# A reordered front of the second expert layer, and attention's last numerator tile on 64 columns per head

### What is the reference?

```python
def phi(x):                                   # attention
    proj = np.einsum('bhsd,df->bhsf', x, w_phi)
    proj = proj - np.max(np.abs(proj), axis=-1, keepdims=True)
    return np.concatenate([np.exp(proj), np.exp(-proj)], axis=-1)
q_p, k_p = (phi(q), phi(k))
kv = np.einsum('bhsf,bhsd->bhfd', k_p, v)
num = np.einsum('bhsf,bhfd->bhsd', q_p, kv)
den = np.einsum('bhsf,bhf->bhs', q_p, np.sum(k_p, axis=2))[..., None] + 1e-06
x = num / den                                 # 2304 tokens x 512
...
h = np.maximum(slot_input[e] @ w1[e], 0.0)    # moe: 8 experts, 4 slots each
slot_out[e] = h @ w2[e]
x = c @ slot_out                              # c: 2304 x 32, softmax by token
...
logits = x @ w_gate                           # moe2
logits = logits - logits.max()
P = np.exp(logits)
for _ in range(8):
    P /= P.sum(1, keepdims=True) + 1e-09
    P /= P.sum(0, keepdims=True) + 1e-09
    P *= N / E
for e in range(E):                            # 8 experts, F = 1024
    out += P[:, e:e + 1] * (np.maximum(x @ w1[e], 0.0) @ w2[e])
```

### What does the change do?

In attention, the fifth tile's product takes 64 columns per head instead of twice 32, and the two pairs of heads (r) go to the two halves of the bank's partitions; two heads lie side by side, and `divide` writes the quotients in two instructions. In the front of the second mixture the four `a_tile` follow one another, the gate's product moves to another bank and is split around the copying of a, and the logits, their maximum and the exponential move into steps 0 to 2 of the opening, with the Sinkhorn rounds three steps later (SINK_AT). The transposition of the first half of slot_out moves ahead of the last products of the first mixture. `first` makes five hidden tiles ahead of the opening (HELD) and the other three inside the first `second`. The low parts of expert 0's w2 are VectorE's for even tiles and GpSimd's for odd ones, with semaphores of their own. The warm-up transposes are counted out anew. The diff:

```diff
 FIRST_BANKS = [0, 1, 2, 5, 6, 0, 1, 2]
-POOL_FROM = 4
 HB = 3
 SINK = 8
+SINK_AT = 3
+GATE_COL = 480
+HELD = 5
 SLOT = F * 4
...
         w2_loaded = [sem("w2_loaded0"), sem("w2_loaded1")]
-        w2_hi, w2_split = sem("w2_hi"), sem("w2_split")
+        w2_hi, w2_split, w2_pool = sem("w2_hi"), sem("w2_split"), sem("w2_pool")
         acur_stored = sem("acur_stored")
...
                 for w in tiles:
-                    sp.wait_ge(w2_split, FT * e + w - 1)
+                    sp.wait_ge(w2_split, FT * e + w - 1 - FT // 2)
                     sp.dma_start(w2raw[:, w % 2, :], w2b_c[e, w]).then_inc(w2_loaded[w % 2], 16)
...
-            for w in range(POOL_FROM, FT):
+            for w in range(1, FT, 2):
                 pool.wait_ge(w2_hi, w + 1)
-                pool.wait_ge(w2_split, w)
-                G.tensor_tensor(w2hl[0][:, 1, w, :], w2first[:, w, :], w2hl[0][:, 0, w, :].bitcast(FP32), ALU.subtract).then_inc(w2_split, 1)
+                G.tensor_tensor(w2hl[0][:, 1, w, :], w2first[:, w, :], w2hl[0][:, 0, w, :].bitcast(FP32), ALU.subtract).then_inc(w2_pool, 1)
...
-            w2_first(0)
...
             def a_rounded(half):
...
             A(aq[:, :], ps[4][:, :F // 4], ACT.Copy).then_inc(aq_stored, 1)
-            w2_first(1)
+            w2_first(0)
             for g in range(4):
...
                         step = TPC * c + tt
+                        if first and j < NC and step == SINK_AT - 1:
+                            act.wait_ge(gmax_stored, 1)
+                            A(p_tok[:, :, :].rearrange("p t e -> p (t e)"), ps[3][:, :NT * E], ACT.Exp, bias=sm[:, 5:6]).then_inc(p_exp, 1)
                         p = (step - LATE_FROM - 1) // 2
...
+            w2_first(1)
             for ft in range(FT):
...
                     w2_first(ft + 1)
-            act.wait_ge(gmax_stored, 1)
-            A(p_tok[:, :, :].rearrange("p t e -> p (t e)"), ps[3][:, :NT * E], ACT.Exp, bias=sm[:, 5:6]).then_inc(p_exp, 1)
             pair(0, first=True)
...
                 n = NI * u + i
-                rows = slice(0, P) if i < BT else slice(64 * (b % 2), 64 * (b % 2) + 64)
+                heads = 4 if i < BT else 2
                 dve.wait_ge(num_ready, n + 1)
-                src = ps[6 + i % 2][rows, :4 * VW].rearrange("p (h c) -> p h c", h=4)
-                dd = den[rows, n % 2, :]
+                src = ps[6 + i % 2][:, :heads * VW].rearrange("p (h c) -> p h c", h=heads)
+                dd = den[:, n % 2, :heads]
                 V.tensor_scalar(dd.unsqueeze(2), src[:, :, DH:VW], 1e-6, None, ALU.add).then_inc(den_added, 1)
...
                 dve.wait_ge(den_inverted, n + 1)
-                dst = x_sb[rows, BT * b + i if i < BT else BT * B + b // 2, 256 * half:256 * half + 256]
-                V.tensor_tensor(dst.rearrange("p (h d) -> p h d", h=4), src[:, :, 0:DH],
-                                dd.unsqueeze(2).broadcast_to([rows.stop - rows.start, 4, DH]), ALU.mult).then_inc(divided, 1)
+                if i < BT:
+                    dst = x_sb[:, BT * b + i, 256 * half:256 * half + 256]
+                    V.tensor_tensor(dst.rearrange("p (h d) -> p h d", h=4), src[:, :, 0:DH], dd.unsqueeze(2).broadcast_to([P, 4, DH]), ALU.mult).then_inc(divided, 1)
+                    return
+                for r in range(2):
+                    rows, to = slice(LEFT * r, LEFT * r + LEFT), slice(LEFT * (b % 2), LEFT * (b % 2) + LEFT)
+                    dst = x_sb[to, BT * B + b // 2, 256 * half + P * r:256 * half + P * r + P]
+                    ins = V.tensor_tensor(dst.rearrange("p (h d) -> p h d", h=2), src[rows, :, 0:DH],
+                                          den[rows, n % 2, :2].unsqueeze(2).broadcast_to([LEFT, 2, DH]), ALU.mult)
+                ins.then_inc(divided, 1)
...
             V.tensor_copy(ct[:, 2048:N], ps[1][:, P:P + N - 2048]).then_inc(ct_dve, 1)
-            dve.wait_ge(chunk_used, 2 * CHUNKS)
-            V.tensor_copy(so[1][:, :], ps[5][:, :]).then_inc(so_dve, 1)
             link(V.memset(gbd[:, :, :], 0.0))
...
             V.tensor_copy(st_view(0), st_psum(0)).then_inc(st_dve, 1)
...
-            dve.wait_ge(gate_ready, 1)
-            for r in range(4):
-                ins = V.tensor_copy(gbd[NS * r:NS * r + NS, r, :], ps[2][NS * r:NS * r + NS, :E])
-            ins.then_inc(gate_stored, 1)
+            dve.wait_ge(chunk_used, 2 * CHUNKS)
+            V.tensor_copy(so[1][:, :], ps[5][:, :]).then_inc(so_dve, 1)
...
-            dve.wait_ge(lg2_ready, 1)
-            V.reduce_max(sm[:, 4:5], ps[3][:, :NT * E], AX.X).then_inc(gmax_found, 1)
-            dve.wait_ge(gmax_row, 1)
-            link(V.reduce_max(sm[0:1, 6:7], ps[3][0:1, 256:256 + P], AX.X))
-            V.tensor_scalar(sm[0:1, 7:8], sm[0:1, 6:7], -1.0, None, ALU.mult).then_inc(gmax_negated, 1)
-            for w in range(2):
-                w2_rest(0, w, w2first[:, w, :], w + 1)
+            def gate_copied():
+                dve.wait_ge(gate_ready, 1)
+                for r in range(4):
+                    ins = V.tensor_copy(gbd[NS * r:NS * r + NS, r, :], ps[3][NS * r:NS * r + NS, GATE_COL:GATE_COL + E])
+                ins.then_inc(gate_stored, 1)
...
+            def gate_maximum(step):
...
+                if step == 0:
+                    dve.wait_ge(lg2_ready, 1)
+                    V.reduce_max(sm[:, 4:5], ps[3][:, :NT * E], AX.X).then_inc(gmax_found, 1)
+                elif step == 1:
+                    dve.wait_ge(gmax_row, 1)
+                    link(V.reduce_max(sm[0:1, 6:7], ps[3][0:1, 256:256 + P], AX.X))
+                    V.tensor_scalar(sm[0:1, 7:8], sm[0:1, 6:7], -1.0, None, ALU.mult).then_inc(gmax_negated, 1)
+                elif step == 2:
+                    dve.wait_ge(gmax_spread, 1)
+                    V.tensor_copy(sm[:, 5:6], ps[3][:, 400:401]).then_inc(gmax_stored, 1)
...
+            w2_rest(0, 0, w2first[:, 0, :], 1)
             for g in range(4):
...
                         if opening:
-                            if 0 < step <= SINK:
-                                columns_even(step - 1)
-                            if step < SINK:
+                            gate_maximum(step)
+                            if 0 < step - SINK_AT <= SINK:
+                                columns_even(step - SINK_AT - 1)
+                            if step == SINK_AT:
+                                dve.wait_ge(p_exp, 1)
+                            if 0 <= step - SINK_AT < SINK:
                                 rows_even()
...
-            dve.wait_ge(gmax_spread, 1)
-            V.tensor_copy(sm[:, 5:6], ps[3][:, 400:401]).then_inc(gmax_stored, 1)
             for ft in range(FT):
                 hidden(0, 0, [ft])
-                if 0 < ft < POOL_FROM - 1:
+                if ft % 2 == 1 and ft < FT - 1:
                     w2_rest(0, ft + 1, w2first[:, ft + 1, :], ft + 2)
-            dve.wait_ge(p_exp, 1)
+            gate_copied()
             pair(0, first=True)
...
                     pe.wait_ge(divided, n)
-                width, row0 = (64, 0) if i < BT else (32, 64 * (u // 2 % 2))
+                if i == BT:
+                    for hh in range(2):
+                        for c in range(2):
+                            for r in range(2):
+                                col = UN * r + 2 * P * i + LEFT * hh
+                                ins = M(ps[6 + i % 2][LEFT * r:LEFT * r + LEFT, VW * hh:VW * (hh + 1)], qp[:, c, col:col + LEFT],
+                                        kv_sb[u % 2][:, r, c, VW * hh:VW * (hh + 1)], start=(c == 0), stop=(c == 1))
+                    ins.then_inc(num_ready, 1)
+                    return
                 for h in range(4):
...
                     for c in range(2):
-                        for w in range(0, 2 * width, width):
-                            col = UN * r + 2 * P * i + 2 * width * hh + w
-                            ins = M(ps[6 + i % 2][row0 + w:row0 + w + width, VW * h:VW * (h + 1)], qp[:, c, col:col + width],
+                        for w in range(0, P, 64):
+                            col = UN * r + 2 * P * i + P * hh + w
+                            ins = M(ps[6 + i % 2][w:w + 64, VW * h:VW * (h + 1)], qp[:, c, col:col + 64],
                                     kv_sb[u % 2][:, r, c, VW * hh:VW * (hh + 1)], start=(c == 0), stop=(c == 1))
...
                         ins.then_inc(ht_ready, 1)
+            def so_transposed(hf):
...
+                pe.wait_ge((so_act, so_dve)[hf], 1)
+                for kt in range(KT):
+                    ins = TR(ps[6 + hf][:, P * kt:P * kt + P], so[hf][:, P * kt:P * kt + P], ident[:, :])
+                ins.then_inc(st_ready, 1)
...
             for hf in range(2):
...
                         keep_warm((0, 8, 26, 34)[fc], ps[2])
+                        if fc == 3:
+                            pe.wait_ge(ct_act, 4)
+                            so_transposed(0)
                     ws = [chunk(CHUNKS + 16 * hf + 4 * fc + g) for g in range(4)]
...
```

(78 more changed lines are left out.)

### What did one profiled run look like?

The page is one execution under the profiler, slowest core; times in us unless marked ns, Lnnn a source line. Parts: engine busy times, 40 slices in busy tenths (PEclk is TensorE's granted clock), DMA queues, the critical chain, the costliest instruction groups (busy, mean ns, idle before and its releaser), DMA issues.

```text
span 1108.3 us, 19306 instructions
## 1 busy us (share of the span) xinstructions
PE 1091.4 (98%) x7993; PEld 894.0 (81%) x7993; DVE 480.5 (43%) x931; ACT 312.1 (28%) x669; POOL 8.4 (1%) x20
## 2 busy tenths in 40 slices
PE   8999999999999999999999999999999999999998
PEld 8899873567688888888888888888888888888886
DVE  6788852155443443334333433443334334333332
ACT  5466541131132332322222321222122213221110
POOL 1000000010000000000000000000000000000000
PEclk9999999999999999999999999999999999999999
DMA  7676249938731010001001100010011001000111
GB/s 259 218 253 219 99 145 357 389 140 255 212 86 48 10 48 20 1 20 46 12 1 26 41 10 3 29 48 1 1 38 39 1 1 38 20 1 29 48 48 48
DMA packets 39958, 91.67 MB, mean 83 GB/s; under 512 B 5184, under 2 KB 5440, under 8 KB 39872
## 3 DMA queue, kind: packets, MB, share of 16 engines
q1 hardware_dynamic: 39872, 90.42, 24.5%
HBM read 82.02 MB, written 4.72 MB: 78 GB/s over the span
## 4 chain that ended last, share of the span: by engine, by line
PE 96%; DMA 2%; DVE 1%; ACT 0%; issue 0%; SPq 0%; POOL 0%; POOLq 0%
PE ps L1068 24%; PE ps L1067 24%; PE ps L1066 24%; PE pj L1052 6%; PE ps L833 4%; PE pj L779 4%; PE ps L810 4%; PE ps L948 1%; PE ps L1014 1%; DMA wslot<-in_moe_w_dram 1%; PE ps L970 1%; PE ps L794 1%; PE pj L886 1%; PE pj L764 1%; DMA w1late<-in_moe_w_dram 1%; PE ps L764 1%
## 5 line engine op out<-in xcount | busy, mean ns | idle before, releaser
L1068 PE MATMUL ps<-w2hl,hsp 128*128 128x512 f32 x1152 | 452.6, 393 | 0.0
L1067 PE MATMUL ps<-w2hl,hsp 128*128 128x512 f32 x1152 | 451.3, 392 | 0.0
L1066 PE MATMUL ps<-w2hl,hsp 128*128 128x512 f32 x1152 | 449.3, 390 | 0.0
L700 DVE SCALAR_TENSOR_TENSOR hsp<-pj,hsp 128x384 fp32r<-128x384 f32 x382 | 191.1, 552 | 525.4 <-ACT hsp L466 525.3
L466 ACT ACTIVATE hsp<-pj 128x384 fp32r<-128x384 f32 x382 | 162.1, 491 | 651.8 <-PE pj L1052 651.8
L1068 PEld LDWEIGHTS ps<-w2hl,hsp 128*128 128x128 f32 x1152 | 216.6, 188 | 46.0
L1067 PEld LDWEIGHTS ps<-w2hl,hsp 128*128 128x128 f32 x1152 | 216.6, 188 | 42.4
L1066 PEld LDWEIGHTS ps<-w2hl,hsp 128*128 128x128 f32 x1152 | 216.7, 188 | 41.9
L708 DVE SCALAR_TENSOR_TENSOR acc<-ps,p_cur,acc 128x512 f32<-128x512 f32 x126 | 93.6, 743 | 12.8 <-PE ps L1068 12.8
L1052 PE MATMUL pj<-ct,a_cur 128*128 128x384 f32 x288 | 68.2, 338 | 0.0
L1052 PEld LDWEIGHTS pj<-ct,a_cur 128*128 128x128 f32 x288 | 53.2, 187 | 9.4
(11 more groups left out here) (150 smaller groups left out, 500.3 us busy)
## 6 DMA issues: line engine op xcount, KB each, us to landing
wslot<-in_moe_w_dram SPq DMA_DIRECT2D x68, 512.0 KB, 7.0
w1late<-in_moe_w_dram SPq DMA_DIRECT2D x56, 256.0 KB, 5.3
w2raw<-in_moe_w_dram SPq DMA_DIRECT2D x56, 256.0 KB, 2.6
vb<-in_v_dram SPq DMA_DIRECT2D x8, 650.0 KB, 4.1
qT<-in_q_dram SPq DMA_DIRECT2D x8, 576.0 KB, 3.9
out_dram<-acc SPq DMA_DIRECT2D x16, 256.0 KB, 2.0
kT<-in_k_dram SPq DMA_DIRECT2D x7, 576.0 KB, 6.2
a_all<-ast SPq DMA_DIRECT2D x28, 128.0 KB, 2.4
```

The source lines that it names most:

```text
L700: V.scalar_tensor_tensor(out=hsp[par][:, 1, ft, :], in0=hidden_bank(n, ft)[:, :CH], scalar=0.0, in1=hsp[par][:, 0, ft, :].bitcast(FP32), o ...
L1066: M(ps[4 + tt][:, :], hi, w[:, 0, ft, :], start=(ft == 0), stop=False)
L1067: M(ps[4 + tt][:, :], hi, w[:, 1, ft, :], start=False, stop=False)
L1068: ins = M(ps[4 + tt][:, :], lo, w[:, 0, ft, :], start=False, stop=(ft == FT - 1))
```

### How fast was the old version?

| | before |
|---|---|
| median of 3 runs | 1108.42 us (1107.81 to 1108.43) |
| the profiled execution: its own time, its span | 1110.24 us, 1108.3 us |
| TensorE busy (PE), share of the span | 1091.4 us, 98% |
| VectorE busy (DVE) | 480.5 us, 43% |
| ScalarE busy (ACT) | 312.1 us, 28% |
| GpSimd busy (POOL) | 8.4 us, 1% |
| mean granted TensorE clock | 0.998 |
| chain that ended last | PE 96%, DMA 2%, DVE 1% |

### What happened to the run time?

The kernel now needs 0.77% less time.

| | before | after |
|---|---|---|
| median of 5 runs | 1108.43 us (1107.81 to 1111.51) | 1101.45 us (1100.88 to 1102.92) |
| ratio, 95% interval | | 0.9923 (0.9909 to 0.9937) |
| span of the profiled execution | 1108.3 us | 1101.0 us |
| TensorE instructions | 7993 | 7865 |

The medians are 7.0 us apart, the spans 7.3 us. The estimated ratio amounts to 8.5 us (7.0 to 10.1); the five runs of before scatter by 3.7 us. The lines of the profile's page after that answer to the earlier trace rows: TensorE's total (busy, share, instructions) and the numerator of the first four tiles.

The account below looks back on a forecast made before the run. The prediction took TensorE to bound the kernel where the change acts, busy for 98% of the span. Its sum was 1108.4 - 1.8 (attention) - 3.0 (front) = 1103.6 us, range 1101.6 to 1106.2.

Parts of the forecast that it names:

- Attention: Fifth tile of eight units: 64 products fewer at 35 ns each, at most 2.2 us; taken as 1.8 us.
- The further discount to 1.8: Attention's fifth tile: about 1.2 us if narrow products were quicker than the mean, at most 2.2; 1.8 us taken.
- Front: Ahead of the long layer: first step ends 4.8 us earlier, less about 1.8 for moved logits and maximum; 3.0 us net.
- The second products: Start of the long layer's second products: near 222.4 instead of 227.05 us, 4.6 us earlier.
- The first step: Long layer's first step, paced by ScalarE's hidden tiles and GpSimd's weights: about 6.9 us against 7.1 before.
- The logits and the steps of their maximum: Moved out of the front, they follow inside the long layer's steady stage and cost about 1.8 us.
- strongest danger: First step: gaps from GpSimd's pace keep the clock low for all 24 products, 4.8 us against 1.6 before.
- price of 1109.5 us: Whole kernel's time, about, with the low clock in the first step, the moved logits and no gain in attention.

### Why was the prediction wrong in its size, and what the change does?

The forecast was 1103.6 us, in a range of 1101.6 to 1106.2, as the sum of 1.8 us won in attention and 3.0 us won ahead of the long layer (the front); the kernel took 1101.45 us. The direction and both mechanisms held: fewer products in attention, where TensorE sets the time, and an earlier start of the long layer. One term was mis-sized.

**Attention: 4.2 us where 1.8 were forecast. This is the main cause of the measured gain, and the step that failed.** The forecast took the line of the profile's page for the numerator, 44.4 us over "x1280", as 35 ns for a product, and multiplied by the 64 products that the change removes. That page counts instructions, and a float32 product of this line is two of them: the program issues 640 products there. A product costs 44.4 / 640 = 69 ns, and 64 of them 4.4 us. The whole kernel's TensorE count would have told it: it falls by 128, not by 64. With attention's part alone put into the old kernel the fifth tile of a unit went from 1.03 to 0.52 us and the time fell by 4.0 us (2.4 to 5.5). The further discount to 1.8, in case narrow products were quicker, had no ground either: an instruction takes 1.03 / 32 = 32 ns on 32 columns and 0.51 / 16 = 32 ns on 64.

**Which part of the new layout pays.** The number of instructions, not the two halves of the bank: with the products ordered so that two in a row wrote the same half, a tile still took 0.52 us and the kernel, in one run, 1101.49 us.

**Front: 2.7 us where 3.0 were forecast.** The second products were to start 4.6 us earlier and did (11.10 to 6.54 us behind the first product of a). The first step was to take 6.9 us, paced by ScalarE and GpSimd, and took 6.75. The logits and the steps of their maximum were to cost 1.8 us inside the opening, and did: the stretch up to the third step's late products grew by 1.4 us, though two Sinkhorn sums of 0.2 us had moved out of it to later steps. What was left out is 0.4 us: the transpositions of slot_out, moved ahead of the first mixture's last products, lengthen that stretch from 9.55 to 9.94 us, since the weights had landed by then and VectorE's copy, not these transpositions, sets what follows.

**What the front's gain is made of.** The stretch from the first product of a to the late products of the third step fell from 30.66 to 27.13 us, of which 0.4 us are the two Sinkhorn sums, done later. Moving the gate is 0.9 us of the rest: with the gate put back and the waits behind it filled with warm-up transposes, it took 28.04 us against 27.13. Starting after five hidden tiles instead of eight is 0.4 us by one trace of the kernel with eight (27.50 us); the granted clock was 0.50 to 0.53 there from 214.6 to 218 us, so how much the place alone is worth is open. What remains, some 1.8 us (30.66 - 27.13 - 0.4, less 0.9 and 0.4), lies by the traces in the eight transposes that stood ahead of the copying of a, in the bank waits, and in GpSimd's low parts, which had followed one another at the end of the step; how it divides among them is not shown.

**The clock.** The forecast's strongest danger was a low clock through the whole first step. It didn't come in the trace of the kernel after: the granted clock is 1.0 from 209.5 to 224.8 us. (The price of 1109.5 us that the forecast gave it doesn't follow from its terms: 1108.4 - 3.0 + 4.8 - 1.6 is 1108.6.) That it stayed away is in part luck: with all eight hidden tiles ahead of the long layer, the same instructions up to the first hidden tile met a clock of 0.53. Nor was the low clock of the old first step (0.53 to 0.67, eight products at 0.43 us) worth the 1.6 us that it seems to hold: with it removed from the old kernel by warm-up transposes, the stretch shortened by 0.2 us, because TensorE then waited 0.9 us for GpSimd.

### What carries over to other kernels?

Before multiplying a mean by a count, find out what is counted: divide the profile's count by the number that the program issues; for float32 products the factor was two here, and for the products of the long layer, on tiles of type fp32r, one (1152 counted for 48 x 3 x 8 issued in one line). Slow products that end just when another engine delivers the next operand are not a loss to be won back; ask what ends last without them. When many products are narrow, put more columns into each: their number set the time here, and not their width (32 ns for an instruction on 32 columns and on 64).

### What was not expected of the hardware?

- A 128x32 product with 65 moving columns took as long per instruction (32 ns) as a 128x64 one. The Trainium skill, TensorEngine Tiling (Array Packing), section Overview, gives up to 2x for a dimension of at most 64 and up to 4x for at most 32, in theory; in this line the narrower tile gained nothing, so the measurement decides.
- The clock was not fixed by the order of the instructions. Up to the first hidden tiles, the kernel after and the one with eight tiles ahead run the same instructions with the same two waits of 0.7 and 0.8 us; the granted clock behind them was 1.0 in the one and 0.53 in the other. The Trainium skill, TensorE: Matmul & The Clock Gate, Part 1, says of a kernel's start that the number of slow products varies from run to run of the same kernel. These two traces differ in that way in the middle of the program.
- Attention varies: in four kernels with the same attention code (after, the gate in the front, the same kept warm, eight tiles ahead) the transposition behind it started at 142.65, 141.65, 144.45 and 140.98 us. The traces put such time partly down to "issue", waits for nothing that the profile shows (1.7 us at one place with the gate kept warm, which has the latest of these starts); its cause is open. The parts of the front were therefore read from stretches, not from totals.
